# One block of engine programs for attention and feed-forward, with the first operands made during attention

**Trace summary.** The page is one execution under the profiler, slowest core; times in us unless marked ns, Lnnn a source line. Parts: engine busy times, 40 slices in busy tenths (PEclk is TensorE's granted clock), DMA queues, the critical chain, the costliest instruction groups (busy, mean ns, idle before and its releaser), DMA issues.

```text
span 1093.7 us, 19624 instructions
## 1 busy us (share of the span) xinstructions
PE 990.3 (91%) x7702; PEld 850.4 (78%) x7702; DVE 725.3 (66%) x1602; ACT 426.0 (39%) x881; POOL 204.8 (19%) x322
## 2 busy tenths in 40 slices
PE   5658999999963589999998997999999999899998
PEld 2126666666643589999998997999999999788887
DVE  7946777777757669788784656768778687812210
ACT  6745776776652211111113554242322313422210
POOL 0014455455546021111101001121111210000000
PEclk9967999999996789999998998999999999999999
DMA  6840644525233001203043321223121222743321
GB/s 222 251 147 1 182 139 120 163 73 167 90 86 139 1 20 63 83 20 106 1 156 107 98 66 44 81 90 107 43 96 74 61 87 85 272 144 108 133 86 39
DMA packets 79819, 110.80 MB, mean 101 GB/s; under 512 B 8816, under 2 KB 50416, under 8 KB 79728
## 3 DMA queue, kind: packets, MB, share of 16 engines
q1 hardware_dynamic: 79728, 109.56, 30.8%
HBM read 67.97 MB, written 41.56 MB: 100 GB/s over the span
## 4 chain that ended last, share of the span: by engine, by line
PE 61%; DVE 6%; issue 1%; ACT 1%; DVEq 0%
PE mlp_bank L1225 40%; PE mlp_bank L1263 14%; PE mlp_bank L1245 7%; DVE t_lo L955 2%; DVE u_lo L950 1%; ACT u_hi L1089 1%; DVE u_r L999 1%; DVE u_r L974 0%; ACT t_hi L1095 0%; DVE u_v L983 0%; DVE u_u L980 0%; DVE t_sums L807 0%; DVE t_sums L805 0%; DVE t_sums L804 0%; DVE dn_l L1012 0%
## 5 line engine op out<-in xcount | busy, mean ns | idle before, releaser
L1225 PE MATMUL mlp_bank<-t_hi,u_hi 128*128 128x288 f32 x1176 | 355.2, 302 | 48.2 <-DVE u_lo L950 23.2
L1225 PE MATMUL mlp_bank<-t_hi,u_lo 128*128 128x288 f32 x1176 | 352.4, 300 | 0.0
L1225 PE MATMUL mlp_bank<-t_lo,u_hi 128*128 128x288 f32 x1176 | 351.3, 299 | 0.0
L1225 PEld LDWEIGHTS mlp_bank<-t_hi,u_hi 128*128 128x128 f32 x1176 | 226.1, 192 | 52.0 <-DVE u_lo L950 23.9
L1225 PEld LDWEIGHTS mlp_bank<-t_lo,u_hi 128*128 128x128 f32 x1176 | 226.7, 193 | 0.0
L1225 PEld LDWEIGHTS mlp_bank<-t_hi,u_lo 128*128 128x128 f32 x1176 | 226.3, 192 | 0.0
L1102 ACT COPY u_p<-mlp_bank 128x288 f32<-128x288 f32 x84 | 33.3, 396 | 299.3 <-PE mlp_bank L1225 299.3
L459 DVE CUSTOM_DVE_ANT_0 at_prob<-at_score,ai_bias 128x576 f32<-128x576 f32 x128 | 91.9, 755 | 49.6 <-PE at_score L588 49.6
L588 PE MATMUL at_score<-ai_qkv 64*128 64x288 f32 x640 | 106.6, 454 | 19.9 <-DVE at_low L459 14.6
L588 PEld LDWEIGHTS at_score<-ai_qkv 64*128 64x128 f32 x640 | 59.9, 198 | 66.7 <-DVE at_low L459 45.5
L435 POOL TENSOR_SCALAR at_prob<-at_prob,at_rinv 128x576 f32<-128x576 f32 x128 | 93.9, 746 | 93.2 <-DVE at_rinv L469 93.2
(11 more groups left out here) (98 smaller groups left out, 1610.7 us busy)
## 6 DMA issues: line engine op xcount, KB each, us to landing
ai_qkv<-in_qkv SPq DMA_DIRECT2D x16, 928.0 KB, 5.3
scratch_g<-u_r SPq DMA_DIRECT2D x24, 576.0 KB, 2.8
g_raw<-scratch_g SPq DMA_DIRECT2D x9, 1536.0 KB, 6.7
scratch_bias<-bias_out SPq DMA_DIRECT2D x36, 295.5 KB, 3.3
scratch_h<-u_r SPq DMA_DIRECT2D x12, 576.0 KB, 2.9
h_raw<-scratch_h SPq DMA_DIRECT2D x8, 864.0 KB, 4.6
ai_bias<-scratch_bias SPq DMA_DIRECT2D x16, 288.0 KB, 4.0
u_raw<-in_moe_w SPq DMA_DIRECT2D x36, 128.0 KB, 3.0
```

Of the source, the lines that this page charges most:

```text
L1225: last = nc.tensor.matmul(to, w[:, which, kt], t[c][:, which, kt], start=(kt == 0 and s == 0), stop=(kt == 1 and s == 2))
```

**Starting point.**

| | before |
|---|---|
| time, median of three | 1095.66 us |
| profiled execution, its time | 1095.52 us |
| its span | 1093.7 us |
| TensorE busy in the span | 990.3 us (91%) |
| VectorE busy | 725.3 us (66%) |
| ScalarE busy | 426.0 us (39%) |
| GpSimd busy | 204.8 us (19%) |
| last matmul group of attention | begins at 319.49 us, 2.65 us |
| first matmul of the feed-forward part | 341.29 us |

**Reference program.**

```python
def _attn_ref(q, k, v, w1, b1, w2):
    scores = scale * np.matmul(q, k.transpose(0, 1, 3, 2))
    ...
    h = np.maximum(x @ w1 + b1, 0.0)
    bias = h @ w2
    scores = scores + bias.transpose(2, 0, 1)[None, :, :, :]
    scores = scores - np.max(scores, axis=-1, keepdims=True)
    attn = np.exp(scores)
    attn = attn / (np.sum(attn, axis=-1, keepdims=True) + 1e-09)
    return np.matmul(attn, v).astype(np.float32)

def _moe_ref(x, w1, w2, w3, w_out):       # 512 -> 768 -> 512
    h = np.maximum(np.maximum(x @ w1, x @ w2), x @ w3)
    return (h @ w_out).astype(np.float32)

def _moe2_ref(x, w_gate, w_val, w_out):   # 512 -> 1536 -> 512
    gate = 1.0 / (1.0 + np.exp(-(x @ w_gate)))
    val = x @ w_val
    return (gate * val @ w_out).astype(np.float32)
```

**Patch.** The two blocks become one: each engine's program of the feed-forward part follows that of attention directly. All buffers in SBUF lie at fixed places of a new map, in which chunk 0's operands, both weight slots and their raw buffers do not overlap what attention uses. During attention, the weight slices 0 and 1 and chunk 0 are loaded and split, in pieces placed between the attention steps. Chunk 1 is split at the end of attention. The first eight sets run by chunk. An activation chunk is now summed in 7 operations and split in 6 steps (before: 4 and 3), and a weight slice in 4 steps (before: 3). The down weights of both layers are loaded and split piece by piece, earlier; the sums of chunk 3 in the second layer move from VectorE to GpSimd. The order of the operands in the seven products changes with it.

```diff
+def first_order(M, N):
+    begin = [(0, 0), (1, 0), (0, 1), (1, 1), (0, 2), (0, 3), (1, 2), (1, 3)]
+    return begin + [(i, c) for i in range(2, N) for c in range(4)]
...
-PRODUCTS = ((0, 0), (4, 1), (3, 2), (5, 3), (1, 0), (6, 2), (2, 3))
+PRODUCTS = ((0, 0, 0), (4, 5, 1), (3, 1, 2), (5, 4, 3), (1, 2, 0), (6, 3, 2), (2, 6, 3))
...
+class Ahead:
+    def sync(self, sp, u):
+        stored = self.carried.x_stored
+        if u == 1:
+            self.up.load_raw(sp, 0)
+            self.up.load_raw(sp, 1)
+        if u in (6, 8):
+            self.up.raw_free(sp, u // 2 - 1)
+            self.up.load_raw(sp, u // 2 - 1)
+        if u in (5, 9, 13):
+            sp.wait_ge(stored[0], 48 * ((u - 1) // 2 + 1))
+            self.load_x(sp, 0, *{5: (0, 2), 9: (2, 3), 13: (3, 4)}[u])
+        if u == 14:
+            sp.wait_ge(stored[1], 48 * 7)
+            self.load_x(sp, 1, 0, 4)
+        if u == 15:
+            sp.wait_ge(stored[0], 48 * 8)
+            sp.wait_ge(self.acts.lo_done[0], 6)
+            self.load_x(sp, 2, 0, 4)
...
+    def vector(self, dve, u, i):
+        x = self.x_raw[0]
+        if u in (4, 6) and i < 4:
+            self.up.weight_low(dve, u // 2 - 2, i)
+        if (u, i) in ((9, 0), (9, 2)):
+            self.acts.low(dve, 0, x, i // 2, 0)
+        if (u, i) in ((13, 0), (13, 2)):
+            self.acts.low(dve, 0, x, 2 + i // 2, 0)
+        if (u, i) == (14, 4):
+            self.acts.low(dve, 0, x, 4, 0)
+        if (u, i) == (15, 1):
+            self.acts.low(dve, 0, x, 5, 0)
...
     def scalar(act):
...
             for i in range(TILES):
...
+                ahead.scalar(act, u, i)
+                if (u, i) == (LAST, 3):
+                    act.wait_ge(biased, count_biased(LAST, TILES - 1, 1))
+                    act.wait_ge(summed, 2 * LAST)
+                    ahead.scalar_end(act, 0, 1)
+                if (u, i) == (LAST, 4):
+                    ahead.scalar_end(act, 1, 3)
         take_out(LAST, 0)
+        ahead.scalar_end(act, 3, 6)
         take_out(LAST, 1)
...
     def gpsimd(pool):
-            weight_sums(up, 0)
-            for c in (1, 3):
-                pool.wait_ge(x_loaded[c], 16)
-                act_sums(pool, nc.gpsimd.tensor_tensor, c, x_raw[c], t_sum[c])
+        ended.bias_read(pool)
+        for c in range(1, CH):
+            pool.wait_ge(x_loaded[c], 16)
+            if c == 2:
+                ended.product_made(pool)
+            acts.all_sums(pool, op, c, x_raw[c], 0)
...
     def vector(dve):
+        for step in range(acts.STEPS):
+            acts.low(dve, 1, x_raw[1], step, 0)
+        for n, (i, c) in enumerate(up.order):
+            combine(up, n, ALU.max)
+            for step in {0: (0, 1), 1: (2,), 2: (3, 4, 5)}.get(n, ()):
+                acts.low(dve, 2, x_raw[2], step, 0)
+            for step in {3: (0, 1), 4: (2, 3, 4, 5)}.get(n, ()):
+                acts.low(dve, 3, x_raw[3], step, 0)
+            if n == EARLY - 2:
+                for part in range(4):
+                    up.weight_low(dve, 2, part)
+            if n >= EARLY and i + 1 < up.N:
+                up.weight_low(dve, i + 1, c)
+            if i == up.N - 2:
+                dn_low(c)
+            if i == up.N - 1 and c == 0:
+                dn_low(4)
...
+        block = ctx.enter_context(nc.Block())
+        @block.sync
+        def _(sp):
+            first.sync(sp)
+            second.sync(sp)
```

More of the change, by code:

```diff
@@ L628, with heads @@
-class Carried:
+    padded = sem("padded")
+    turned = sem("turned")
+    turned_r = sem("turned_r")
+    taken_lower = sem("taken_lower")
+    taken_upper = sem("taken_upper")
+    taken_r = sem("taken_r")
+    scored = sem("scored")
+    biased = sem("biased")
+    exped = sem("exped")
+    eps_done = sem("eps_done")
+    inverted = sem("inverted")
+    normed = sem("normed")
+    summed = sem("summed")
+    out_done = sem("out_done")
+    stored = given.carried.x_stored
+    def heads(i):
+        return range(1) if i == 0 else range(2)
@@ new lines, in later, with sync, store @@
+    def later(u, i, by):
+        u, i = divmod(step(u, i) + by, TILES)
+        return (u, i) if u < UNITS else None
+    def sync(sp):
+        def store(u):
+            e, pair, b = u % 2, u // B, u % B
+            sp.wait_ge(out_done, 2 * u + 2)
+            top = x_dram[pair * P:pair * P + D, b * S:b * S + S]
+            low_rows = x_dram[pair * P + D:pair * P + P, b * S:b * S + S]
+            sp.dma_start(top, xo[e][0:D, :]).then_inc(stored[e], 16)
+            sp.dma_start(low_rows[:, 0:FULL * P], xo[e][D:P, REM:S]).then_inc(stored[e], 16)
+            sp.dma_start(low_rows[:, FULL * P:S], xo[e][D:P, 0:REM]).then_inc(stored[e], 16)
+        given.last_bias(sp, S * H // P)
+        for u in range(UNITS):
+            if u % B == B - 1 and u < LAST:
+                for i in range(TILES):
+                    sp.wait_ge(biased, count_biased(u, i, 1))
+                    given.load_bias(sp, u // B + 1, i)
+            if u and u + 2 < UNITS:
+                sp.wait_ge(summed, 2 * u)
+                given.load(sp, u + 2)
+            if u:
+                store(u - 1)
+            ahead.sync(sp, u)
+        store(LAST)
@@ new lines, in scalar, with exps, take_lower, take_out @@
+    def scalar(act):
+        def exps(u, i):
+            for a in heads(i):
+                n = row(i, a)
+                act.wait_ge(biased, count_biased(u, i, 1 if i == 0 else a))
+                nc.scalar.activation(probs(i, a), probs(i, a), ACT.Exp, scale=-1.0, bias=low[:, n:n + 1],
+                                     accum_out=total[:, n:n + 1]).then_inc(exped, 1)
+        def take_lower(u, i):
+            to = turned_p[u % 2]
+            act.wait_ge(turned, step(u, i) + 1)
+            if i == 0:
+                wait(act, summed, 2 * u - 2)
+                nc.scalar.copy(blocks(to)[:, 0:STEPS, WIDE - REM:WIDE],
+                               turn[0][:, 0:STEPS * REM].rearrange("p (n c) -> p n c", c=REM)).then_inc(taken_lower, 1)
+            else:
+                at = REM + P * (i - 1)
+                nc.scalar.copy(to[:, :, 0:FULL, at:at + REM],
+                               turn[0][:].rearrange("p (a n c) -> p a n c", a=2, c=REM)).then_inc(taken_lower, 1)
+        def take_out(u, half):
+            act.wait_ge(summed, 2 * u + half + 1)
+            if half == 0:
+                wait(act, stored[u % 2], 48 * (u // 2))
+            nc.scalar.copy(xo[u % 2][:, HALF * half:HALF * half + HALF], outp[:, 0:HALF]).then_inc(out_done, 1)
+        exps(0, 0)
+        exps(0, 1)
+        for u in range(UNITS):
+            for i in range(TILES):
+                if u and i == 1:
+                    take_out(u - 1, 0)
+                if u and i == 4:
+                    take_out(u - 1, 1)
+                if later(u, i, 2):
+                    exps(*later(u, i, 2))
+                take_lower(u, i)
+                ahead.scalar(act, u, i)
[5 more added lines that the diff above has]
+                    ahead.scalar_end(act, 1, 3)
+        take_out(LAST, 0)
+        ahead.scalar_end(act, 3, 6)
+        take_out(LAST, 1)
@@ new lines, in tensor, with turn_tile, one, scores @@
+    def tensor(pe):
+        def turn_tile(u, i):
+            pe.wait_ge(normed, count(u, i, heads(i)[-1]))
+            wait(pe, taken_lower, step(u, i))
+            wait(pe, taken_upper, step(u, i))
+            if i == 1:
+                wait(pe, taken_r, u)
+            halves = slice(0, REM), slice(REM, P)
+            def one(to, at, src, c, half):
+                rows = halves[half]
+                return nc.tensor.transpose(to[:, at:at + REM], src[rows, c:c + P], ident[rows, rows])
+            if i == 0:
+                for n in range(STEPS):
+                    for half in range(2):
+                        last = one(turn[half], REM * n, prob_rem, REM * (1 - half) + P * n, half)
+            else:
+                both = prob[:, 2 * (i - 1):2 * i].rearrange("p a j -> p (a j)")
+                at = [P * n for n in range(FULL)] + [S + REM + P * n for n in range(FULL)]
+                edge = (i - 1) * P
+                one(turn[0], 0, both, at[0], 0)
+                one(turn_r, edge + REM, both, FULL * P, 1).then_inc(turned_r, 1)
+                for n in range(1, 2 * FULL):
+                    one(turn[0], REM * n, both, at[n], 0)
+                    one(turn[1], REM * (n - 1), both, at[n - 1], 1)
+                pe.wait_ge(turned_r, FULL * u + i)
+                one(turn_r, edge, both, FULL * P, 0)
+                last = one(turn[1], REM * (2 * FULL - 1), both, at[-1], 1)
+            last.then_inc(turned, 1)
+        def scores(u, i):
+            e = u % given.LOADS
+            if i == 0:
+                pe.wait_ge(loaded[e], 16 * (u // given.LOADS + 1))
+            wait(pe, biased, count_biased(u, i, 0) - 1)
+            for half in range(2):
+                cols = slice(HALF * half, HALF * half + HALF)
+                for a in range(2):
```

(156 more changed lines are left out.)

1402 lines of the change are left out of this document (627 added, 775 removed).

**Outcome.** New time over old: 1.025, so slower.

| | before | changed |
|---|---|---|
| time, median | 1096.12 us (1094.65 to 1099.32) | 1124.3 us (1123.36 to 1125.02) |
| ratio to before | | 1.025, 95% interval 1.023 to 1.028 |
| span of the profiled execution | 1093.7 us | 1122.7 us |
| granted TensorE clock, mean | 0.958 | 0.956 |

The account below looks back on a forecast made before the run. The prediction took TensorE to set the end in both layers, idle at the seam. It summed 51 won − 15 given back − 3 in attention + 4 for down weights = 37 us, so 1058 us, range 1047 to 1068.

Parts of the forecast that it names:

- The gain at the seam: Between attention and the first sets of products: about 51 us of TensorE waits and slow sets winnable, 15 us given back.
- The waits of 41 us: TensorE's waits at the seam before the change: 23.2 us for weight lows, 18.0 us for activation lows.
- the sum allowed for 12 us: New waits in the first sets: about 4 us at set 0, 4.5 us before set 5, 4 us of small ones.
- The cost to attention: During attention: lows, casts and sums inserted in order among the softmax steps should cost 3 us.
- the strongest rival: Each of 80 attention steps lengthens 0.6 us as inserted work delays score reduction: 48 us, about 1104 us; unlikely, slower 0.03.
- The 4 us for the earlier down weights: Before the first down product: splitting down weights earlier removes most of the 3.9 us wait for first h lows; 4 us gained.
- 5.6 us each: Steady stretch before the change: 1015 matmuls in 135 us, or 5.6 us for a set of 42.

**Why the prediction was wrong.**

The main cause of the slowdown is one placement that the prediction passed over: in the changed kernel, VectorE makes the fourth low part of each weight slice behind its combine of the previous slice's fourth set, that is, behind the last product before TensorE needs that very low (the fault, below). With casts and lows of this one part moved a set earlier, the kernel took 1055.5 us instead of 1124.3, ratio to before 0.965 (0.962 to 0.967). The same placement put into the kernel before made it 1185.6 us, ratio 1.084 (1.081 to 1.087). And with the cast early and the low inside the same fourth combine, ahead of the fifth product, the changed kernel took 1055.9 us.

- **The gain at the seam** was put at 51 us to be won less 15 given back, 36 us. The mechanism held, and what was given back was less: at the ninth set the changed kernel was 41.1 us ahead, so about 10 us. The waits of 41 us had become 6.6 us, where the sum allowed for 12 us. Undone one at a time in the version without the fault, making operands during attention was worth 19 us (1074.9 us without), the order of the first sets 8 us (1064.1 us), and the single block 9 us (1064.8 us with two blocks, where chunk 1's casts had to move behind the barrier: TensorE waited 3.0 us at the barrier and 4.7 us for ScalarE, busy with these casts).
- **The cost to attention** was put at 3 us, and the strongest rival was that each of its 80 steps would lengthen. Neither came: attention's last products began at 322.1 us, before at 321.7 us. With the work moved behind attention they began at 322.1 us too.
- **The 4 us for the earlier down weights** were a whole wait to be removed: the wait before the first down product fell from 3.9 to 2.7 us, so 1.2 us. A mis-sized term, of no weight here.
- **The step that failed** is that nothing else was in the sum: of the sets behind the seam it was assumed that they would go on at 5.6 us each. The diff said otherwise: where the kernel before had the slice's lows behind its second and third set, it now had one behind each, the last of them behind the fourth. TensorE waited 44.5 us more for these lows in 16 places, 1.5 to 3.3 us each, and behind 13 of them ran part of the next set at the lower clock: 17 matmuls in 3.8 us at a granted clock of 0.55 in one place, against 33 in 4 us at 1.00. Its busy time for the same matmuls is 25.8 us longer (1005.9 against 980.1 us without the fault). Together 70 us between the ninth set and the end, which turns 41 us ahead into 29 us behind.
- **Why a low of 0.7 us costs so much.** Behind the seventh product VectorE has first an add (0.45 us), in two of three slices of the first layer and every second of the second also two maxima or multiplications (0.82 us), and then the low. And this is when a weight slot comes free and GpSimd begins its sums, beside which the pair took 1.67 us and the low 1.21 us. Where GpSimd had no sums left, the same work made TensorE wait 1.89 us in place of 3.27 us. In every second slice of the second layer the cast of the part came late as well, behind the last sigmoid. Moving the casts alone gave 12.6 us of the 69 us (1111.7 us): five waits became 6.5 us shorter in all, and the clock no longer fell behind them.

No run moved GpSimd's sums away, so its part of the waits is an estimate. Eight of the 16 waits lasted 3.27 us and would be 1.4 us shorter each by the wait without it. The other lows with GpSimd beside them took 0.3 us (two) or 0.6 us (four) longer than the 0.68 us of one alone. Together that is some 14 of the 44.5 us. The greater part is VectorE's and ScalarE's order alone.

**What to carry to other kernels.**

When a loop's work for the next round is spread over this round's steps, ask of its last piece which step it stands behind: if that is the step after which the piece is needed, the bottleneck engine waits once a round, and a short piece repeated 16 times cost more here (70 us) than a whole seam gave (41 us). Check a change's steady part as well as the place it is made for, and price a gap on TensorE with the slow matmuls behind it, which added about half as much again here (25.8 us to 44.5 us, and 27.4 us to 60.7 us with the same placement in the kernel before). The order of an engine's program gives this away without a run: list what stands between the last product and the next operand.

**What the runs showed of the hardware.**

VectorE subtracts and maxima with both operands in SBUF took 1.4 to 2.6 times as long while GpSimd worked on SBUF beside it (1.67 against 0.82 us for two of 288 columns, 1.98 against 0.75 us for one of 576), and adds with one operand in PSUM kept their 0.45 us. So idle GpSimd time is no free place for VectorE's work: with six lows (about 5 us) moved there, VectorE's busy time stayed the same (718.6 against 718.5 us). The kernel's ratio was 0.960 (0.957 to 0.963), against 0.965 (0.962 to 0.967), and some 2 of these 3 us came from casts moved in the same run.

A short idle time of TensorE did not always cost clock. In the changed kernel with the casts alone moved, seven waits for weight lows of 1.2 to 1.5 us were each followed by 7 us at a granted clock of 1.00, and nine of 1.9 to 3.3 us by 7 us at 0.76 to 0.78. In the changed kernel one wait of 2.84 us was followed by 1.00 too, and three others of the same length were not, so the length of the wait alone does not decide it.

I had not expected the casts to carry 12.6 us, nor TensorE's slower matmuls to carry a third of the loss: of the 70 us between the changed kernel and the version without the fault, 44.5 us are waits and 25.8 us a longer busy time of TensorE for the same 7702 matmuls.
